# Expert outputs kept with features on rows, and shares applied to the hidden values from a table

## The edit

The experts' down projections swap operands: the weights are held and the hidden values move, so `acc` holds features on rows, in three chunks of 512 tokens (the middle chunk takes the last 256 tokens of both halves). The shares are transposed once, stored to memory and read back as a table that is the same on all partitions: for each expert into `kept` (786 KB written), and in parts for expert 0 into `shares0`. In experts 1 to 7, VectorE multiplies the clamped hidden values by this table before they are split. GpSimd scales expert 0's sum. After the last expert nothing is transposed; `acc` is split straight into `xT_hi` and `xT_lo`.

```diff
+        shares = kept[:, :, :, :].rearrange("p b k n -> p (b k n)")
...
+        X2_POOL = (1, 3, 5, 7)
+        def chunk(x, c):
+            both = x.rearrange("p (b n) -> p b n", b=B)
+            return both[:, :, BANK:S] if c == 1 else both[:, c // 2, 0:BANK]
...
 # SyncE
+            def load_shares(e):
+                table = prob_d.rearrange("(t e) p -> e t p", e=E)
+                table = table[e:e + 1] if isinstance(e, int) else table[bass.ds(e, 1)]
+                sp.dma_start(shares.rearrange("p (t n) -> p t n", n=P), table.to_broadcast([P, TT, P]))\
+                    .then_inc(s_pb, 16)
...
+            load_weights(1, 0)
+            sp.wait_ge(s_pcopy, 1)
+            sp.dma_start(prob_d, lmax_diag[0:TT * E, :]).then_inc(s_pd, 16)
+            sp.wait_ge(s_pd, 16)
+            sp.wait_ge(s_tlo, 2)
+            load_shares(1)
+            first_shares(0)
+            first_shares(1)
+            sp.wait_ge(s_scl, 4)
+            first_shares(2)
+            for j in range(1, PIECES):
+                load_weights(1, j)
+            with sp.Fori(2, E) as e:
+                load_weights(e, 0)
+                sp.wait_ge(s_act, e * (8 * PIECES) - 8 * PIECES)
+                load_shares(e)
+                for j in range(1, PIECES):
+                    load_weights(e, j)
...
 # GpSimd
+            split_weights(PIECES, 0)
+            for i in range(TT):
+                c = i // SUB
+                pool.wait_ge(s_pb0[c], 32 if c == 1 else 16)
+                pool.wait_ge(s_yev, (PIECES - 1) * TT + i + 1)
+                pool.tensor_tensor(out=acc[:, i, :], in0=acc[:, i, :], in1=shares0[:, c % 2, :], op=ALU.mult)\
+                    .then_inc(s_scl, 1)
+            for j in range(1, PIECES):
+                split_weights(PIECES + j, j)
...
+            for n, i in enumerate(X2_POOL):
+                c, k = divmod(i, SUB)
+                pool.wait_ge(s_x2hi, i + 1)
+                pool.tensor_tensor(out=chunk(xT_lo[:, k, :], c), in0=flat(acc[:, i, :], c),
+                                   in1=f32(chunk(xT_hi[:, k, :], c)), op=ALU.subtract).then_inc(s_x2p, 1)
...
 # ScalarE
+            def shared(s, j, b):
+                g = s * 2 + b
+                copy_pair(g, j, b)
+                first_part(s, j, b, 0)
+                copy_sum(g, j, b)
+                for n in range(1, 4):
+                    first_part(s, j, b, n)
...
-                    relus(s, j, 0)
-                    relus(s, j, 1)
+                    shared(s, j, 0)
+                    shared(s, j, 1)
...
+            for i in range(TT):
+                c, k = divmod(i, SUB)
+                act.wait_ge(s_yev, (MS - 1) * TT + i + 1)
+                nc.scalar.copy(chunk(xT_hi[:, k, :], c), flat(acc[:, i, :], c)).then_inc(s_x2hi, 1)
...
 # VectorE
+            def share_product(g, j, b, n):
+                tile, at = parts(j, b)[ORDER[n]], b * S + ORDER[n] % 2 * TH
+                dve.wait_ge(s_add, g * 5 + (n + 2))
+                nc.vector.scalar_tensor_tensor(out=tile, in0=tile, scalar=0.0, in1=shares[:, at:at + TH],
+                                               op0=ALU.max, op1=ALU.mult).then_inc(s_act, 1)
...
-                        last = nc.vector.scalar_tensor_tensor(out=acc[:, i, :], in0=y, scalar=share,
-                                                              in1=acc[:, i, :], op0=ALU.mult, op1=ALU.add)
+                    last = nc.vector.tensor_tensor(out=acc[:, i, :], in0=y, in1=acc[:, i, :], op=ALU.add)
...
             def expert(e, last=False):
+                dve.wait_ge(s_pb, e * 16)
...
-                        relu_group(s, j, b)
+                        product_group(s, j, b, share_product)
...
 # TensorE, down()
                     if b == 0 and t >= 4:
-                        pe.wait_ge(s_hlo, g * 4 + (4 + t - 3))
+                        pe.wait_ge(s_hlo, g * 4 + (7 if experts else 4 + t - 3))
...
+                        if experts:
+                            ...
+                            pe.matmul(dst, w_hi, x_hi, start=(f == 0), stop=False)
+                            pe.matmul(dst, w_hi, x_lo, start=False, stop=False)
+                            last = pe.matmul(dst, w_lo, x_hi, start=False, stop=(f == 1))
+                            continue
...
-                    for k in range(KT):
-                        last = pe.transpose(x2_bank(t)[:, k * P:(k + 1) * P], acc[:, t, k * P:(k + 1) * P],
-                                            ident[:, :])
...
+                        pe.wait_ge(s_x2p, len(X2_POOL))
+                        pe.wait_ge(s_x2lo, TT - len(X2_POOL) if b else 2 * SUB - len(X2_POOL))
```

More of the change, by code:

```diff
@@ L145, in attention_moe_ffn @@
         kept = sb(moe, "kept", [P, B, 2, TH])
+        shares0 = sb(moe, "shares0", [P, 2, BANK])
+        shares = kept[:, :, :, :].rearrange("p b k n -> p (b k n)")
         mix_x = w_sum[:, :, :, :].rearrange("p m k n -> p (m k n)").rearrange("p (k n) -> p k n", k=2)
@@ L218, in attention_moe_ffn @@
         s_scl = sem("s_scl")
-        s_x2t = sem("s_x2t")
+        s_pturn = sem("s_pturn")
+        s_pcopy = sem("s_pcopy")
+        s_pd = sem("s_pd")
+        s_pb = sem("s_pb")
+        s_pb0 = [sem(f"s_pb0{c}") for c in range(CH)]
+        s_x2p = sem("s_x2p")
         s_x2hi = sem("s_x2hi")
@@ L251, in parts, with flat @@
             return roles(j, b)[0:4]
-        def x2_bank(t):
-            return spot(MS - 1, (7, 6, 7, 6, 7, 6, 0, 1, 2, 3, 0, 1)[t])
+        prob_d = nc.dram_tensor("prob_d", (TT * E, P), F32, kind="Internal").ap()
+        X2_POOL = (1, 3, 5, 7)
+        def chunk(x, c):
+            both = x.rearrange("p (b n) -> p b n", b=B)
+            return both[:, :, BANK:S] if c == 1 else both[:, c // 2, 0:BANK]
+        def flat(x, c):
+            return x.rearrange("p (b n) -> p b n", b=B) if c == 1 else x
         ROUNDS = ((0, "end"), (1, "down"), (1, "end"), (2, "up"), (2, "down"), (2, "end"), (3, "up"), (3, "down"))
@@ L329, in load_weights, with first_shares @@
                 sp.dma_start(raw_dn[:, :, :].rearrange("p f n -> p (f n)"), piece(w_down)).then_inc(s_rdn, 16)
+            def load_shares(e):
[3 more added lines that the diff above has]
+                    .then_inc(s_pb, 16)
+            def first_shares(c):
+                table = prob_d.rearrange("(b t e) p -> e b t p", e=E, b=B)
+                rows = slice(SUB, S // P) if c == 1 else slice(0, SUB)
+                for b in ((0, 1) if c == 1 else (c // 2,)):
+                    size = BANK // 2 if c == 1 else BANK
+                    at = b * size if c == 1 else 0
+                    sp.dma_start(shares0[:, c % 2, at:at + size].rearrange("p (t n) -> p t n", n=P),
+                                 table[0:1, b, rows].to_broadcast([P, size // P, P]))\
+                        .then_inc(s_pb0[c], 16)
             for j in range(1, PIECES):
                 load_weights(0, j)
-            with sp.Fori(1, NX) as e:
+            load_weights(1, 0)
[16 more added lines that the diff above has]
+                    load_weights(e, j)
+            with sp.Fori(E, NX) as e:
                 for j in range(PIECES):
@@ L428, in _ @@
                 split_weights(s, s, plain=s in PLAIN)
-            with pool.Fori(1, E) as e:
+            split_weights(PIECES, 0)
[7 more added lines that the diff above has]
+                split_weights(PIECES + j, j)
+            with pool.Fori(2, E) as e:
                 for j in range(PIECES):
                     split_weights(e * PIECES + j, j)
+            for n, i in enumerate(X2_POOL):
[3 more added lines that the diff above has]
+                                   in1=f32(chunk(xT_hi[:, k, :], c)), op=ALU.subtract).then_inc(s_x2p, 1)
             for s in range(MS, NS):
@@ L588, in sigmoid @@
                 if done:
-                    act.wait_ge(s_act, done - 4 + n + 1)
+                    act.wait_ge(s_act, (MS - PIECES) * 8 + done - 4 + n + 1)
                 nc.scalar.activation(spare[:, n, :], parts(j, b)[ORDER[n]], ACT.Sigmoid, scale=GELU_RATE)\
@@ L593, in first_part @@
             def first_part(s, j, b, n):
-                act.wait_ge(s_act, (s - MS) * 8 + b * 4 + n + 1)
+                act.wait_ge(s_act, s * 8 + (b * 4 + n + 1 - 8 * PIECES))
                 nc.scalar.copy(hidden(b, ORDER[n]), parts(j, b)[ORDER[n]]).then_inc(s_hhi, 1)
+            def shared(s, j, b):
[5 more added lines that the diff above has]
+                    first_part(s, j, b, n)
             def gelus_plain(s, j, b):
@@ L642, in weights @@
                 round_down(s, j)
[L644 to L648, removed]
             weights(1, 1, plain=True)
@@ L673, in _, with expert @@
                 weights(s + 1, s + 1)
-            act.wait_ge(s_sink, SINK_BASE + 8 * SINK_ROUNDS)
-            scale_first(range(TB))
-            def expert(e, first=False, last=False):
+            act.wait_ge(s_pturn, 1)
+            nc.scalar.copy(lmax_diag[0:TT * E, :], spot(PIECES - 1, 3)[0:TT * E, 0:P]).then_inc(s_pcopy, 1)
```

(95 more changed lines are left out.)

## The computation

```python
P = np.exp(logits)                      # 1536 x 8, then eight rounds of row and column scaling
for e in range(8):
    h = np.maximum(x @ w1[e], 0.0)      # 512 -> 1024
    out += P[:, e:e + 1] * (h @ w2[e])  # 1024 -> 512
# second layer: 512 -> 2048 -> 512
h = out @ w_in
g = h * (1.0 / (1.0 + np.exp(-1.702 * h)))
y = g @ w_out
```

## Baseline

| what | value |
|---|---|
| median of 3 runs | 1367.95 us (1367.39 to 1368.0) |
| the profiled execution | 1367.98 us, span 1366.1 us |
| TensorE busy | 1353.2 us (99%) |
| VectorE / ScalarE / GpSimd busy | 863.9 / 494.4 / 394.7 us |
| VectorE outputs of an expert, 128x512 (L1113) | x336, 750 ns each |
| GpSimd subtraction of 128x512 | 1284 ns each |
| load of a piece's up weights | 512 KB, 3.2 us to landing |
| granted TensorE clock | 0.999 |

### Profiler output for the unedited kernel

One profiled execution on the slowest core, in us unless ns is written; L12 is line 12 of the kernel. 1 busy time (PEld: TensorE's weight loads), 2 busy tenths in 40 slices (PEclk: granted clock), 3 DMA queues, 4 the chain that ended last, 5 costly groups with the idle time before them and its releaser, 6 DMA issues.

```text
span 1366.1 us, 21107 instructions
## 1 busy us (share of the span) xinstructions
PE 1353.2 (99%) x7190; PEld 1207.8 (88%) x7190; DVE 863.9 (63%) x1625; ACT 494.4 (36%) x1015; POOL 394.7 (29%) x297
## 2 busy tenths in 40 slices
PE   8999999999999999999999999999999999999999
PEld 6778999999999999999999999999999998888888
DVE  6768676656655555565655555565565578666666
ACT  6863224333322222333332222333333245443332
POOL 2340322222333322222233332222223210233320
PEclk9999999999999999999999999999999999999999
DMA  7501000101011110000001110000000110011102
GB/s 257 207 32 32 32 31 32 32 31 32 32 35 43 46 31 31 31 31 31 31 31 45 38 41 31 31 31 31 32 32 31 48 46 1 31 32 46 36 13 93
DMA packets 19090, 60.73 MB, mean 44 GB/s; under 512 B 2624, under 2 KB 3648, under 8 KB 18496
## 3 DMA queue, kind: packets, MB, share of 16 engines
q1 hardware_dynamic: 19008, 59.80, 12.9%
HBM read 56.64 MB, written 3.15 MB: 44 GB/s over the span
## 4 chain that ended last, share of the span: by engine, by line
PE 96%; DVE 2%; ACT 1%; POOL 0%; issue 0%; DMA 0%; POOLq 0%; ACTq 0%; DVEq 0%
PE bank L1385 16%; PE bank L1386 16%; PE bank L1387 16%; PE bank L1326 14%; PE bank L1329 14%; PE bank L1328 14%; PE bank L1470 2%; PE bank L1455 2%; PE bank L1435 2%; PE bank L1479 0%; PE bank L1588 0%; POOL bias L360 0%; PE bank L1289 0%; DVE bank L1030 0%; DMA cnt_i<-counts 0%
## 5 line engine op out<-in xcount | busy, mean ns | idle before, releaser
L1385 PE MATMUL bank<-w_hi,hid_hi 128*128 128x512 f32 x960 | 374.5, 390 | 1.3 <-DVE hid_lo L1035 1.3
L1386 PE MATMUL bank<-w_lo,hid_hi 128*128 128x512 f32 x960 | 373.8, 389 | 0.0
L1387 PE MATMUL bank<-w_hi,hid_lo 128*128 128x512 f32 x960 | 373.7, 389 | 0.0
L1113 DVE SCALAR_TENSOR_TENSOR acc<-bank,prob,acc 128x512 f32<-128x512 f32 x336 | 252.0, 750 | 178.1 <-PE bank L1387 176.3
L416 POOL TENSOR_TENSOR w_lo<-raw_up,w_hi 128x1024 fp32r<-128x1024 f32 x40 | 97.2, 2430 | 787.0 <-ACT w_hi L446 787.0
L1326 PE MATMUL bank<-xT_hi,w_hi 128*128 128x384 f32 x704 | 237.8, 338 | 4.4 <-issue 2.3
L1329 PE MATMUL bank<-xT_hi,w_lo 128*128 128x384 f32 x704 | 237.2, 337 | 0.0
L1328 PE MATMUL bank<-xT_lo,w_hi 128*128 128x384 f32 x704 | 236.7, 336 | 0.0
L554 ACT COPY spare<-bank 128x384 f32<-128x384 f32 x72 | 34.5, 479 | 527.1 <-PE bank L1329 527.1
L1385 PEld LDWEIGHTS bank<-w_hi,hid_hi 128*128 128x128 f32 x960 | 180.2, 188 | 37.9 <-issue 2.0
L1387 PEld LDWEIGHTS bank<-w_hi,hid_lo 128*128 128x128 f32 x960 | 180.2, 188 | 37.6
(11 more groups left out here) (123 smaller groups left out, 1513.3 us busy)
## 6 DMA issues: line engine op xcount, KB each, us to landing
raw_up<-w_up SPq DMA_DIRECT2D x40, 512.0 KB, 3.2
raw_dn<-w_down SPq DMA_DIRECT2D x40, 512.0 KB, 3.3
k_sb<-k_band SPq DMA_DIRECT2D x6, 512.0 KB, 6.9
v_sb<-v_band SPq DMA_DIRECT2D x6, 512.0 KB, 7.7
y<-acc SPq DMA_DIRECT2D x12, 256.0 KB, 2.1
q_sb<-qT SPq DMA_DIRECT2D x8, 256.0 KB, 4.6
k_sb<-k_band SPq DMA_DIRECT2D x2, 1024.0 KB, 10.9
v_sb<-v_band SPq DMA_DIRECT2D x2, 1024.0 KB, 13.0
```

The source lines that it names most:

```text
L1113: last = nc.vector.scalar_tensor_tensor(out=acc[:, i, :], in0=y, scalar=share, in1=acc[:, i, :], op0=ALU.mult, op1=ALU.add)
L1385: pe.matmul(dst, hi, w2_hi[:, j % 2, f, :], start=(f == 0), stop=False)
L1386: pe.matmul(dst, hi, w2_lo[:, j % 2, f, :], start=False, stop=False)
L1387: last = pe.matmul(dst, lo, w2_hi[:, j % 2, f, :], start=False, stop=(f == 1))
```

## Timing with the edit

The edit cost 1.2% of the run time.

The changed kernel takes 1383.41 us (median of four runs, 1382.31 to 1384.65) against 1367.74 us for the kernel before: a ratio of 1.0116, interval 1.0103 to 1.0128. It is slower by 15.7 us.

What follows compares the result with a forecast made beforehand. TensorE, busy 99% of the span, was taken to bound the kernel. Transposes -5.5, piece waits +8 and expert 1's start +4 gave +6.5, rounded to +7: 1375 us, 8 times in 10 within 1365 to 1385.

Steps and rivals of the forecast that it cites:

- The start of expert 1: Once, at expert 1: transposing, storing and loading the shares, then twelve GpSimd products, would cost 4 us.
- The wait in each expert piece: In 28 share pieces, ScalarE's pair copies for TensorE would come 0.1 to 0.5 us late, likely 0.3: 8 us.
- The remedy that the forecast named: In expert pieces: copying the pair before the last first part, as the GELU code does, avoids the pair copies' lateness.
- The gain of the dropped transposes: After the last expert: 48 transposes dropped from TensorE's path, about 0.1 us each, save 5 to 6 us.
- Splitting the rows: After the last expert: copying and splitting rows straight from acc should nearly hide behind the last down projection.
- The expected small costs at the start: At expert 1: VectorE 3 us late for its first product, next weights 1 to 2 us late; 4 us estimated together.
- The weights behind GpSimd's twelve products: At expert 1: twelve GpSimd products of about 1.28 us precede the next piece's weights, making them 1 to 2 us late.

## Looking back

### Why the prediction was right in direction and too small in size

The forecast was 1375 us, 7 us slower; measured were 1383.4, 15.7 us slower.

**The main cause of the slowdown is the first load of the table of shares.** Expert 1's first combination on VectorE waits for it. The load was issued at 232.7 us and VectorE started at 245.0; TensorE stood for 6.9 us and then ran at a granted clock of 0.55 for 5 us. The start of expert 1 cost 9.4 us in all. The forecast had put it at 4 us, about 3 of them VectorE's lateness, beside weight loads of 512 KB that land in 3.2 us. This was the term that was mis-sized most: 768 KB in runs of 512 B took 12.0 us here, and 13.4 as the median of the seven such loads. With the table stored so that each partition reads one run of 6 KB, the same bytes landed in 4.1 us and the kernel took 1374.1 us, 9.3 less; its start of expert 1 cost 0.9 us. The two longer waits in the first pieces of experts 4 and 5 (1.1 us) were gone too, so they come with the slow loads, though which wait makes them late is not shown. The forecast also put at nothing what the half clock behind such a wait costs, here about 2.2 us. The page "DMA: Bandwidth & Descriptors" of the Trainium skill, section "Specifications", gives 512 B as the smallest transfer for line rate; this load did not reach the rate of the longer runs with it (13.4 against 4.1 us), and the measurement decides.

**The wait in each expert piece was right in place and size.** The product by the shares was said to delay ScalarE's first-part copy and, behind it in the queue, the two pair copies that TensorE needs, by likely 0.3 us in each of 28 pieces, 8 us. Measured: 0.23 us a piece, 6.4 us in 28. The first of the two copies put ahead of the last first-part copy, the second left behind it, took it away (1376.9 us; all but one piece 30.96 to 31.01 us). The remedy that the forecast named, both copies early as the GELU code has them, was wrong: with it the kernel took 1383.2 us, because the copies then held up the first part and through it VectorE's pair sum. The GELU pieces themselves have this wait: in the kernel before, TensorE's product after the pair sum starts 0.35 us after its neighbour at 1219.30, and a piece there takes 31.25 us.

**The gain of the dropped transposes was mis-sized: 5 to 6 us were forecast and 0.6 came.** The forecast charged all 48 at 0.1 us of the path. For the 24 inside the last expert's down projection that was right: it took 16.5 us instead of 19.3. The 24 behind it stood where the path had already passed to ScalarE's first sigmoid and VectorE's mixing of the second layer's inputs (30.8 us of VectorE in both kernels): with three quarters of all transposes left out, the kernel before gained only 2.2 us, and its first up projection of the second layer got 1.95 us shorter almost for nothing. The change then spent most of the gain. Of the 2.8 us won in the last expert's down projection, the wait of the last share piece took 0.3, the later end of VectorE's mixing 1.4, and a stretch of half clock on TensorE at the second layer's start 0.5, which leaves the 0.6. Splitting the rows was taken to be nearly hidden, but two VectorE subtractions of 0.69 us took 2.3 us each behind GpSimd's weight subtractions, and the next weights and the sigmoid came later. With only GpSimd's order turned the kernel took 1381.0 us, and 3.1 us instead of 0.6 were won after the last expert: 2.0 by the earlier sigmoid, 0.5 because TensorE's clock stayed at 1.00 there. In that kernel three other subtractions took 1.55 to 1.67 us, but before the last expert's products ended, where they cost nothing: it is the place of the collision that costs.

**The expected small costs at the start were mostly none.** The weights behind GpSimd's twelve products were charged 1 to 2 us; with the table read in long runs, the whole start of expert 1 cost 0.9 us against the kernel before, and VectorE still waited 3.5 us for the load in it.

With the table in long runs, the pair copies around the last first-part copy and GpSimd's order turned, the kernel took 1365.5 us, 1.9 us less than the kernel before (ratio 0.9988, 0.9978 to 0.9997): the idea of the change is worth about the transposes' 2 us, and its losses were in a load's layout and in the order of work on two engines.

### What to carry to other kernels

Price a load by the length of its contiguous runs in memory, from a row of the same run length, and give the first use of a table as much time as that load needs: storing this table in another order was worth 9.3 us. A wait in a tight loop often sits on a neighbour's queue; before moving instructions ahead of the late one, check that each of them is ready at its new place, and move only those. Work taken from the busiest engine counts only up to the point where another engine's chain takes over; look for that point in the trace before multiplying a price by a count.

### What the runs showed of the hardware that was not expected

- The same 768 KB, read by all 128 partitions from the same memory rows, took 13.4 us in runs of 512 B and 4.1 us in runs of 6 KB (medians of seven; about 59 and 192 GB/s); the span had 10,884 packets fewer for seven such loads and those of `shares0`. A weight load of 512 KB issued 4 us behind a slow one took 11.2 us, where the median of all is 3.4.
- After 6.9 us of waiting, TensorE ran at a granted clock of 0.55 from 246 to 251 us, with up products 0.32 us apart instead of 0.17. At the second layer's start the changed kernel waited 0.6 and 2.3 us before its clock fell to half. The kernel with the table in long runs waited 0.6, 2.3 and 1.9 us at the same place and kept full clock. So the same waits came with either clock, and the runs do not show what decided. The windows of the two, in this order:

```profile
1145.00:1151.50 6.50, 5.17 (x12) 3.57 (x12) 5.78 (x9) 3.73 (x8) 0.00 (x0) 0.50 0.01 3
...
1132.00:1142.00 10.00, 5.81 (x25) 4.34 (x24) 9.21 (x13) 5.12 (x10) 0.00 (x0) 1.00 0.01 2
```

- A VectorE subtraction with both inputs in SBUF lasted 2.35 and 2.32 us beside GpSimd subtractions of 2.46 and 2.90 us, and ended 0.54 us after them; VectorE additions with one input in PSUM kept their 0.68 us.
